# Scoring both head groups of a chunk at one point between the feed-forward products

## The chip, the cores and the metric

The kernel runs on one core of one Trainium2 chip. The metric is the device time in microseconds of one execution. Three executions of the kernel before took 1727.46, 1728.37 and 1730.7 us, so their median is 1728.37 us.

## What is computed

An attention whose keys and values are averaged over groups of 8 positions is followed by two feed-forward layers, all in fp32. Cut to what matters:

```python
B, H, S, D = 8, 8, 576, 64            # 72 pooled keys per head
k_p, v_p = mean of k, v over 8 neighbouring positions
attn = softmax(q @ k_p.T / sqrt(D))
x = (attn @ v_p), heads side by side   # 4608 tokens x 512
h = x @ w_in1;  g = piecewise quadratic of h;  x2 = g @ w_out1    # 512 -> 2048 -> 512
h = x2 @ w_in2; g = h - tanh(h);               y  = g @ w_out2
```

## The kernel before

The 4608 tokens are cut into nine blocks of 512. Layer 1 is run over blocks 0 to 8 and layer 2 over blocks 9 to 17 of `block_body`. Every large product is made to fp32 accuracy from three fp32r matmuls: each operand is held as a rounded high part and a remainder (`x_hi`, `x_lo`, `win_hi`, `win_lo`, `g_hi`, `g_lo`, and so on), and high*high, high*low and low*high are added up.

A block has 16 steps `s`. In step `s` TensorE (PE) makes `second_product(s)` (12 matmuls, L460, into the four banks of `acc_ps`) and then `first_product(s + 3)` (12 matmuls, L452, into one bank of `h_ps` or, once in a block, of `att_ps`). VectorE (DVE) and ScalarE (ACT) turn the 512 columns of a first product into `g_hi` and `g_lo`: `clip` (DVE, L731), `bend` (ACT, L605), `gate` (DVE, L737), `round_gate` (ACT, L613), `split_gate` (DVE, L726). The last raises `g_split`, for which PE waits ahead of `second_product` and, since a bank is used again, ahead of `first_product`.

The attention of block n + 1 is woven into the layer-1 steps of block n, for n + 1 from 1 to 8. Two PSUM banks, `att_ps` and `score_ps`, serve it. The places where PE leaves the products for it are called points here: one lies between the two products of a step, the other at its end. There is

- `scores` (L476, plain fp32): for each chunk of query rows and each of two groups of four heads, one unit of two matmuls (the profile records four). A block of 512 tokens holds four chunks of 128 rows. Where the boundary between two batch elements falls inside a chunk (blocks 1, 3, 5 and 7) that chunk is cut into two of 64 rows, and there are five. Chunk c is scored in step c + 2: head group 0 at the middle of the step into `att_ps`, head group 1 at its end into `score_ps`. Each unit waits on `shift_done` for the unit before the last to have left its bank.
- the softmax of a unit: `find_max` (DVE, L782), `shift` (DVE, L791), `exponent` (ACT, L630); for the chunk, `sum_rows` (DVE, L799), `add_eps`, `invert` (L810) and `normalise` (GpSimd, POOL, L413 and L420). On DVE, head group 0 stands at the end of a step; head group 1 stands in the next step, between `clip` and `gate`.
- `turn` (L487, fp32 transposes, four or five per turn): five turns, in steps 9 (middle and end), 10, 12 and 13; each is rounded on ACT (`round_turn`) and split on DVE (`split_turn`, L818 and L823).
- `mix` (L496 and L497, fp32r): four mixes, in steps 11 (end), 13, and two in 14, the results of which become `x_hi` and `x_lo` of the next block (`round_x1`, `split_x1`, L828).

So a block with five chunks has 17 points, one with four has 15. The order of the work on each engine is written out by hand: each engine's stream has its own `block_body`. In block 0, ACT also rounds weights (`round_w`) at the end of steps 0 to 4, and POOL splits the last two pieces of weights (`split_w`, L425) after the last `normalise`, while DVE has `place_v` (L761, L765) in step 8.

Of the kernel before, what the change touches and what calls it, by code (L numbers as in the profile page):

```python
# [27 lines left out]
GROUPS = 2  # L28
# [72 lines left out]
def build(nc, qT, kT, v, w_in1, w_out1, w_in2, w_out2, yT):  # L101
    with ExitStack() as ctx:
# [343 lines left out]
        def _(pe):  # L446
# [54 lines left out]
            def attention(n, s, late):  # L501
                units = GROUPS * len(chunks(n))
                k = 2 * (s - 2) + int(late)
                if 0 <= k < units:
                    scores(n, k)
                if s == 9 and not late:
                    pe.wait_ge(tail_done, before(n + 1))
                    turn(n, TAIL_TURN, att_ps)
                if s == 9 and late:
                    pe.wait_ge(norm_done, before(n + 1))  # L510
                    turn(n, 1, score_ps)
                if s == 10 and not late:

                    pe.wait_ge(turn_split, TURNS * n + 1)
                    turn(n, 2, att_ps)
                if s == 11 and late:
# [3 lines left out]
                if s == 12 and not late:  # L520
# [3 lines left out]
                if s == 13 and not late:  # L524
# [4 lines left out]
                if s == 14 and not late:  # L529
# [5 lines left out]
            def block_body(blk, layer, att=None, refill=None):  # L535
                t0 = FT * blk
                x = (blk - BLOCKS) % 2
                for s in range(FT):
# [4 lines left out]
                    if att is not None:  # L543
                        attention(att, s, late=False)
# [9 lines left out]
                    if att is not None:  # L554
                        attention(att, s, late=True)
# [45 lines left out]
        def _(act):  # L601
# [55 lines left out]
            def block_body(blk, layer, att=None, steps_w=None, layer_w=None):  # L657
                t0 = FT * blk
                for s in range(FT):
                    ahead = 1 if blk + 1 < BLOCKS else 2  # L660
                    if att is not None and s == 10:
                        round_turn(att, 1, score_ps)
# [13 lines left out]
                    if att is not None:  # L676
                        nch = len(chunks(att))
                        if 0 <= s - 3 < nch:
                            exponent(att, s - 3, 1)
                        if 0 <= s - 2 < nch:  # L680
                            exponent(att, s - 2, 0)
                        if s == 9:
                            if att < BATCH:
                                round_v(att)
                            round_turn(att, 0, att_ps)
                        if s == 10:
# [36 lines left out]
        def _(dve):  # L723
# [113 lines left out]
            def block_body(blk, layer, att=None):  # L837
                t0 = FT * blk
                nch = len(chunks(att)) if att is not None else 0
                for s in range(FT):  # L840
# [5 lines left out]
                    if att is not None and s == 10:  # L846
                        split_turn(att, 1, score_ps)
# [7 lines left out]
                    if s + 2 < FT or blk + 1 < 2 * BLOCKS:  # L855
# [7 lines left out]
                        if 0 <= s - 3 < nch:  # L863
                            find_max(att, s - 3, 1)
                            shift(att, s - 3, 1)
                        gate(t0 + s + 2, (s + 2) % FT, now)
                    if 0 <= s - 2 < nch:
                        find_max(att, s - 2, 0)
                        shift(att, s - 2, 0)
                    if 0 <= s - 3 < nch:  # L870
                        sum_rows(att, s - 3)
                    if att is not None:
# [8 lines left out]
                        if s == 9:  # L881
                            split_turn(att, 0, att_ps)
                        if s == 10:
# [71 lines left out]
```

## Time and profile before

| | us |
|---|---|
| median of three runs | 1728.37 |
| the profiled execution, its own time | 1728.9 |
| its span, first to last instruction | 1727.2 |
| PE busy | 1691.2 (98%) |
| DVE busy | 783.0 (45%) |
| ACT busy | 499.2 (29%) |
| POOL busy | 190.3 (11%) |

The mean granted TensorE clock of the span is 0.992 of full speed. Busy times are unions of the instructions' spans on an engine. A matmul's recorded span is longer than its share of the stream, since matmuls are pipelined; what one costs is read from the distance between starts.

### The profile page before, as it was taken

To read this page: it belongs to the slowest core of one execution; us is meant where nothing else is said; L and a number is where in the kernel's file an instruction comes from. 1 tells how busy PE (TensorE), PEld (TensorE's weight loads), DVE (VectorE), ACT (ScalarE), POOL (GpSimd) and SP (SyncE) were. 2 spreads that over 40 slices of the span, in tenths; PEclk is the share of its full clock that TensorE was granted. 3 is DMA by queue.
4 is the path that set the end of the run, shared out by engine and by line. 5 is a ranking of instruction groups with operands and counts; after the bars stand their busy time and mean duration, and the time that the engine had idled before them with its cause. 6 is when DMAs were issued, how large, how long until landed. Compare 5 with 4: busy or idle time off the path is not lost.

```text
span 1727.2 us, 17969 instructions
## 1 busy us (share of the span) xinstructions
PE 1691.2 (98%) x7688; PEld 1396.1 (81%) x7688; DVE 783.0 (45%) x1225; ACT 499.2 (29%) x824; POOL 190.3 (11%) x141
## 2 busy tenths in 40 slices
PE   3989999999999999999999999999999999999998
PEld 3778887888878888788888888888888888888887
DVE  6675657566564747545444232323232323232322
ACT  3522232323323233222334222222222222222221
POOL 4730202011030202101034100000000000000000
PEclk8999999999999999999999999999999999999999
DMA  9101121020202102010124010101010101010000
GB/s 315 56 28 49 38 76 38 28 86 28 76 10 77 37 28 86 1 49 1 49 88 156 1 50 0 50 0 49 0 50 1 49 1 45 5 37 13 25 1 25
DMA packets 40208, 77.71 MB, mean 45 GB/s; under 512 B 3264, under 2 KB 3264, under 8 KB 40128
## 3 DMA queue, kind: packets, MB, share of 16 engines
q1 hardware_dynamic: 40128, 76.56, 13.1%
q8 instruction: 60, 0.98, 0.2%
q14 instruction: 20, 0.16, 0.0%
HBM read 57.67 MB, written 18.87 MB: 44 GB/s over the span
## 4 chain that ended last, share of the span: by engine, by line
PE 97%; DVE 1%; POOL 1%; SPq 1%; DMA 0%; ACT 0%; issue 0%; POOLq 0%
PE acc_ps L460 45%; PE h_ps L452 33%; PE att_ps L452 7%; PE score_ps L452 6%; PE score_ps L496 1%; PE score_ps L476 1%; PE att_ps L476 1%; PE att_ps L487 1%; DVE stage L765 1%; PE att_ps L496 0%; PE score_ps L497 0%; SPq L290 0%; DMA v_raw<-v 0%; POOL v_raw L397 0%; POOL prob L420 0%; PE score_ps L487 0%
## 5 line engine op out<-in xcount | busy, mean ns | idle before, releaser
L460 PE MATMUL acc_ps<-g_hi,wout_hi 128*128 128x512 f32 x1152 | 454.6, 395 | 0.0
L460 PE MATMUL acc_ps<-g_hi,wout_lo 128*128 128x512 f32 x1152 | 449.1, 390 | 0.0
L460 PE MATMUL acc_ps<-g_lo,wout_hi 128*128 128x512 f32 x1152 | 448.7, 390 | 0.0
L452 PE MATMUL h_ps<-x_hi,win_hi 128*128 128x512 f32 x828 | 330.1, 399 | 5.8 <-DVE g_lo L726 4.3
L452 PE MATMUL h_ps<-x_hi,win_lo 128*128 128x512 f32 x828 | 323.9, 391 | 0.0
L452 PE MATMUL h_ps<-x_lo,win_hi 128*128 128x512 f32 x828 | 323.5, 391 | 0.0
L737 DVE TENSOR_TENSOR h_ps<-h_ps,bent 128x512 f32<-128x512 f32 x207 | 144.4, 697 | 269.3 <-ACT bent L609 206.1
L460 PEld LDWEIGHTS acc_ps<-g_hi,wout_lo 128*128 128x128 f32 x1152 | 216.2, 188 | 46.1
L460 PEld LDWEIGHTS acc_ps<-g_hi,wout_hi 128*128 128x128 f32 x1152 | 216.3, 188 | 44.8 <-issue 1.6
L460 PEld LDWEIGHTS acc_ps<-g_lo,wout_hi 128*128 128x128 f32 x1152 | 216.5, 188 | 43.3
L726 DVE TENSOR_TENSOR g_lo<-h_ps,g_hi 128x512 fp32r<-128x512 f32 x207 | 143.0, 691 | 127.2 <-ACT g_hi L613 126.4
L605 ACT ACTIVATE bent<-bent 128x512 f32<-128x512 f32 x144 | 91.0, 632 | 346.9 <-DVE bent L731 345.9
L452 PEld LDWEIGHTS h_ps<-x_hi,win_hi 128*128 128x128 f32 x828 | 156.2, 189 | 38.9 <-POOL wout_lo L425 4.6
L452 PEld LDWEIGHTS h_ps<-x_hi,win_lo 128*128 128x128 f32 x828 | 156.0, 188 | 33.8
L452 PEld LDWEIGHTS h_ps<-x_lo,win_hi 128*128 128x128 f32 x828 | 156.2, 189 | 30.9
L613 ACT CAST g_hi<-h_ps 128x512 fp32r<-128x512 f32 x207 | 120.7, 583 | 102.5 <-DVE h_ps L737 102.5
L731 DVE TENSOR_SCALAR bent<-h_ps 128x512 f32<-128x512 f32 x135 | 92.9, 688 | 107.2 <-PE h_ps L452 105.2
L609 ACT ACTIVATE bent<-h_ps 128x512 f32<-128x512 f32 x72 | 43.1, 598 | 218.5 <-PE h_ps L452 218.5
L737 DVE TENSOR_TENSOR att_ps<-att_ps,bent 128x512 f32<-128x512 f32 x45 | 31.5, 700 | 122.8 <-ACT bent L609 116.5
L397 POOL TENSOR_TENSOR stage<-stage 128x1536 f32<-128x1536 f32 (+1 forms) x14 | 37.5, 2675 | 431.6 <-DMA stage<-v 431.1
L452 PE MATMUL att_ps<-x_hi,win_hi 128*128 128x512 f32 x180 | 70.0, 389 | 0.0
L452 PE MATMUL att_ps<-x_lo,win_hi 128*128 128x512 f32 x180 | 70.0, 389 | 0.0
(128 smaller groups left out, 1525.8 us busy)
## 6 DMA issues: line engine op xcount, KB each, us to landing
stage<-kT SPq DMA_DIRECT2D x16, 576.0 KB, 4.8
q_sb<-qT SPq DMA_DIRECT2D x9, 1024.0 KB, 4.9
x2T_scratch<-out_sb SPq DMA_DIRECT2D x9, 1024.0 KB, 4.2
x_lo<-x2T_scratch SPq DMA_DIRECT2D x9, 1024.0 KB, 7.3
yT<-out_sb SPq DMA_DIRECT2D x9, 1024.0 KB, 5.1
win_raw<-w_in SPq DMA_DIRECT2D x8, 1024.0 KB, 6.0
wout_raw<-w_out SPq DMA_DIRECT2D x8, 1024.0 KB, 7.8
stage<-v SPq DMA_DIRECT2D x7, 1024.0 KB, 5.8
```

The costliest lines, as they stand in the source:

```text
L397: nc.gpsimd.tensor_tensor(raw[:, :, 0:width], raw[:, :, 0:width], raw[:, :, width:2 * width], ALU.add).then_inc(v_halved, 1)
L452: last = nc.tensor.matmul(h_bank(j, layer), w[:, c, j * P:(j + 1) * P], x_[:, c, :], start=(c == 0 and i == 0), stop=(c == KT - 1 and i == 2))
L460: last = nc.tensor.matmul(acc_ps[:, m, :], w[:, j, m * P:(m + 1) * P], g[:, j % GRING, :], start=(j == 0 and i == 0), stop=(j == FT - 1 an ...
L476: last = nc.tensor.matmul(score_bank(n, k)[0:rows, e * 2 * KEYS:(e + 1) * 2 * KEYS], q_sb[:, p, first:first + rows], k_diag[:, b % 2, p, : ...
L487: last = nc.tensor.transpose(bank[:, first:first + rows], cols, ident[0:rows, 0:rows])
L496: nc.tensor.matmul(bank[:, at_], w[:, b % 2, p, :], x[:, p % PRING, at_], start=(i == 0), stop=False)
L605: nc.scalar.activation(bent[:, j % 2, :], bent[:, j % 2, :], ACT.Square, bias=0.5, scale=0.5).then_inc(bent_done, 1)
L609: nc.scalar.activation(bent[:, j % 2, :], h_bank(j, 2), ACT.Tanh).then_inc(bent_done, 1)
L613: nc.scalar.copy(g_hi[:, j % GRING, :], h_bank(j, layer)).then_inc(g_hi_done, 1)
L726: nc.vector.tensor_tensor(g_lo[:, j % GRING, :], h_bank(j, layer), g_hi[:, j % GRING, :].bitcast(F32), ALU.subtract).then_inc(g_split, 1)
L731: nc.vector.tensor_scalar(bent[:, j % 2, :], h_bank(j, 1), 1.0, -1.0, ALU.min, ALU.max).then_inc(clip_done, 1)
L737: nc.vector.tensor_tensor(h, h, bent[:, j % 2, :], ALU.max if layer == 1 else ALU.subtract).then_inc(gate_done, 1)
```

## The change

`attention` is called once in a step, between the two products, and no longer at the step's end. Both head groups of a chunk are scored there, one behind the other. The turn of pair 0 (turn 1) follows the tail turn in the middle of step 9, and `mix` 0 stands ahead of turn 3 in the middle of step 12. A block of five chunks now has 10 points, one of four chunks 9. On DVE, `find_max` and `shift` of head group 1 stand directly behind those of head group 0, at the end of the same step, and `split_turn` 1 directly behind `split_turn` 0 in step 9; on ACT the same holds for `exponent` and `round_turn`. Banks, semaphores and the instructions themselves are the same. In the changed kernel the lines of DVE's functions lie 7 lower: L719 is `split_gate`, L724 `clip`, L730 `gate`, L775 `find_max`, L784 `shift`.

```diff
--- before.py
+++ after.py
@@ -498,35 +498,32 @@
                                             stop=True)
                 last.then_inc(mixed, 1)
 
-            def attention(n, s, late):
-                units = GROUPS * len(chunks(n))
-                k = 2 * (s - 2) + int(late)
-                if 0 <= k < units:
-                    scores(n, k)
-                if s == 9 and not late:
+            def attention(n, s):
+                if 0 <= s - 2 < len(chunks(n)):
+                    for g in range(GROUPS):
+                        scores(n, GROUPS * (s - 2) + g)
+                if s == 9:
                     pe.wait_ge(tail_done, before(n + 1))
                     turn(n, TAIL_TURN, att_ps)
-                if s == 9 and late:
                     pe.wait_ge(norm_done, before(n + 1))
                     turn(n, 1, score_ps)
-                if s == 10 and not late:
+                if s == 10:
 
                     pe.wait_ge(turn_split, TURNS * n + 1)
                     turn(n, 2, att_ps)
-                if s == 11 and late:
+                if s == 12:
                     if n < BATCH:
                         pe.wait_ge(v_split, n + 1)
                     mix(n, 0, score_ps)
-                if s == 12 and not late:
 
                     pe.wait_ge(turn_split, TURNS * n + 3)
                     turn(n, 3, att_ps)
-                if s == 13 and not late:
+                if s == 13:
                     pe.wait_ge(x1_split, PAIRS * n + 1)
                     mix(n, 1, score_ps)
                     pe.wait_ge(turn_split, TURNS * n + 4)
                     turn(n, 4, att_ps)
-                if s == 14 and not late:
+                if s == 14:
                     pe.wait_ge(x1_split, PAIRS * n + 2)
                     mix(n, 2, score_ps)
                     pe.wait_ge(turn_split, TURNS * n + 5)
@@ -541,7 +538,7 @@
                         pe.wait_ge(w_split, refill + 2 * (s // WCH) + 2)
                     second_product(s)
                     if att is not None:
-                        attention(att, s, late=False)
+                        attention(att, s)
                     j = s + LAG
                     if j < FT:
                         if refill is not None and j % WCH == 0:
@@ -551,8 +548,6 @@
                         if layer == 1 and j >= 5:
                             pe.wait_ge(g_split, t0 + j - 1)
                         first_product(j, layer, x)
-                    if att is not None:
-                        attention(att, s, late=True)
 
                 if blk + 1 < 2 * BLOCKS:
                     if att is not None:
@@ -658,8 +653,6 @@
                 t0 = FT * blk
                 for s in range(FT):
                     ahead = 1 if blk + 1 < BLOCKS else 2
-                    if att is not None and s == 10:
-                        round_turn(att, 1, score_ps)
                     if s + 1 < FT or blk + 1 < 2 * BLOCKS:
                         round_gate(t0 + s + 1, (s + 1) % FT, layer if s + 1 < FT else ahead)
                     if att is not None and s == 13:
@@ -675,14 +668,14 @@
                         bend(t0 + s + 2, (s + 2) % FT, layer if s + 2 < FT else ahead)
                     if att is not None:
                         nch = len(chunks(att))
-                        if 0 <= s - 3 < nch:
-                            exponent(att, s - 3, 1)
                         if 0 <= s - 2 < nch:
                             exponent(att, s - 2, 0)
+                            exponent(att, s - 2, 1)
                         if s == 9:
                             if att < BATCH:
                                 round_v(att)
                             round_turn(att, 0, att_ps)
+                            round_turn(att, 1, score_ps)
                         if s == 10:
                             round_turn(att, 2, att_ps)
                         if s == 12:
@@ -843,8 +836,6 @@
                         split_gate(t0 + s + 1, (s + 1) % FT, layer if s + 1 < FT else ahead)
                     if 0 <= s - 4 < nch:
                         add_eps(att, s - 4)
-                    if att is not None and s == 10:
-                        split_turn(att, 1, score_ps)
                     if s == 14:
                         if att is not None:
                             split_x1(att, 1, score_ps)
@@ -860,13 +851,12 @@
                             invert(att, s - 4)
                         if att is not None and s == 13:
                             split_x1(att, 0, score_ps)
-                        if 0 <= s - 3 < nch:
-                            find_max(att, s - 3, 1)
-                            shift(att, s - 3, 1)
                         gate(t0 + s + 2, (s + 2) % FT, now)
                     if 0 <= s - 2 < nch:
                         find_max(att, s - 2, 0)
                         shift(att, s - 2, 0)
+                        find_max(att, s - 2, 1)
+                        shift(att, s - 2, 1)
                     if 0 <= s - 3 < nch:
                         sum_rows(att, s - 3)
                     if att is not None:
@@ -880,6 +870,7 @@
                                 split_v(att)
                         if s == 9:
                             split_turn(att, 0, att_ps)
+                            split_turn(att, 1, score_ps)
                         if s == 10:
                             split_turn(att, 2, att_ps)
                         if s == 12:
```

The order of PE around the first scoring point of a 64-row chunk in block 2 (the attention of block 3), before. L460 is `second_product`, L476 `scores`, L452 `first_product`:

```order
L460 MATMUL acc_ps<-g_hi,wout_lo 128x512
L476 MATMUL att_ps<-k_diag,q_sb 64x144 [waits shift_done]
L476 MATMUL att_ps<-k_diag,q_sb 64x144
L452 MATMUL h_ps<-x_hi,win_hi 128x512 [waits g_split]
L452 MATMUL h_ps<-x_lo,win_hi 128x512
```

and with the change:

```order
L460 MATMUL acc_ps<-g_hi,wout_lo 128x512
L476 MATMUL att_ps<-k_diag,q_sb 64x144 [waits shift_done]
L476 MATMUL att_ps<-k_diag,q_sb 64x144
L476 MATMUL score_ps<-k_diag,q_sb 64x144 [waits shift_done]
L476 MATMUL score_ps<-k_diag,q_sb 64x144
L452 MATMUL h_ps<-x_hi,win_hi 128x512 [waits g_split]
L452 MATMUL h_ps<-x_lo,win_hi 128x512
```

The unit of `score_ps`, which stood behind the twelve matmuls of L452, has moved ahead of them.

The order of DVE in one scoring step of block 0 (the attention of block 1), before, from one `split_gate` (L726) to the next. L731 is `clip`, L782 and L791 are `find_max` and `shift`, L737 is `gate`, L799 `sum_rows`, L805 and L810 the reciprocal of the sum:

```order
L726 TENSOR_TENSOR g_lo<-h_ps,g_hi 128x512 [waits g_hi_done]
L805 TENSOR_SCALAR row_sum<-row_sum 64x8 [waits sum_done]
L731 TENSOR_SCALAR bent<-h_ps 128x512 [waits h_done]
L810 RECIPROCAL row_rcp<-row_sum 64x8 [waits eps_done]
L782 TENSOR_REDUCE row_max<-score_ps 64x4 [waits scores_done]
L791 TENSOR_TENSOR prob<-score_ps,row_max 64x288 [waits max_done]
L737 TENSOR_TENSOR h_ps<-h_ps,bent 128x512 [waits bent_done]
L782 TENSOR_REDUCE row_max<-att_ps 128x4 [waits scores_done]
L791 TENSOR_TENSOR prob<-att_ps,row_max 128x288 [waits max_done]
L799 TENSOR_REDUCE row_sum<-prob 64x8 [waits exp_done]
L726 TENSOR_TENSOR g_lo<-h_ps,g_hi 128x512 [waits g_hi_done]
```

and with the change:

```order
L719 TENSOR_TENSOR g_lo<-h_ps,g_hi 128x512 [waits g_hi_done]
L798 TENSOR_SCALAR row_sum<-row_sum 64x8 [waits sum_done]
L724 TENSOR_SCALAR bent<-h_ps 128x512 [waits h_done]
L803 RECIPROCAL row_rcp<-row_sum 64x8 [waits eps_done]
L730 TENSOR_TENSOR h_ps<-h_ps,bent 128x512 [waits bent_done]
L775 TENSOR_REDUCE row_max<-att_ps 128x4 [waits scores_done]
L784 TENSOR_TENSOR prob<-att_ps,row_max 128x288 [waits max_done]
L775 TENSOR_REDUCE row_max<-score_ps 128x4 [waits scores_done]
L784 TENSOR_TENSOR prob<-score_ps,row_max 128x288 [waits max_done]
L792 TENSOR_REDUCE row_sum<-prob 64x8 [waits exp_done]
L719 TENSOR_TENSOR g_lo<-h_ps,g_hi 128x512 [waits g_hi_done]
```

The pair on `score_ps` has left the place between `clip` and `gate` and now stands between the pair on `att_ps` and the row sums, ahead of the next `split_gate`.

## Rows read from the trace of the kernel before

**Rows 1.** The page's first section: busy time of each engine, share, instructions.
```profile
PE 1691.2 (98%) x7688; PEld 1396.1 (81%) x7688; DVE 783.0 (45%) x1225; ACT 499.2 (29%) x824; POOL 190.3 (11%) x141
```
**Rows 2.** PE's waits: waiting line, releaser, us in total, times, longest.
```profile
PE h_ps L452 <- DVE g_lo L726: 4.3, 1, 4.3
```
**Rows 3.** The chain of waits, a stretch of layer 2: start us, us, what.
```profile
1017.36 8.16 PE acc_ps L460 x36
```
**Rows 4.** Timeline of PE, a 128-row chunk: start us, us, instruction, count.
```profile
300.15 0.65 PE L476 MATMUL att_ps<-k_diag,q_sb 128*128 128x144 f32 x4
300.54 0.49 PE L452 MATMUL h_ps<-x_hi,win_hi 128*128 128x512 f32 x1
...
303.41 0.65 PE L476 MATMUL score_ps<-k_diag,q_sb 128*128 128x144 f32 x4
```
**Rows 5.** Timeline of PE, a 64-row chunk.
```profile
279.24 0.70 PE L476 MATMUL att_ps<-k_diag,q_sb 128*64 128x144 f32 x4
...
282.86 0.70 PE L476 MATMUL score_ps<-k_diag,q_sb 128*64 128x144 f32 x4
```
**Rows 6.** Timeline of PE, scores of block 0 ahead of all products.
```profile
14.03 1.88 PE L476 MATMUL acc_ps<-k_diag,q_sb 128*128 128x144 f32 x14
15.74 0.41 PE L476 MATMUL att_ps<-k_diag,q_sb 128*128 128x144 f32 x2
```
**Rows 7.** Timeline of PE, turns 0 and 1 with four chunks, then with five.
```profile
216.63 0.60 PE L487 MATMUL att_ps<-ident,prob_tail 128*128 128x128 f32 x4
...
219.81 0.60 PE L487 MATMUL score_ps<-ident,prob 128*128 128x128 f32 x4
...
317.55 0.91 PE L487 MATMUL att_ps<-ident,prob_tail 128*128 128x128 f32 x5
...
321.06 0.91 PE L487 MATMUL score_ps<-ident,prob 128*128 128x128 f32 x5
```
**Rows 8.** Timeline of DVE and POOL in block 0, steps 8 and 9.
```profile
104.27 9.47 DVE L765 TENSOR_TENSOR stage<-v_sum,own_tail 128x256 f32<-128x256 f32 x2
...
103.76 5.06 POOL L425 TENSOR_TENSOR win_lo<-win_raw,win_hi 128x2048 fp32r<-128x2048 f32 x1
108.78 4.68 POOL L425 TENSOR_TENSOR wout_lo<-wout_raw,wout_hi 128x2048 fp32r<-128x2048 f32 x1
```
**Rows 9.** Timeline of PE, turn 1 of block 0 behind its longest wait.
```profile
119.33 0.63 PE L452 MATMUL h_ps<-x_hi,win_lo 128*128 128x512 f32 x1
119.89 0.81 PE L487 MATMUL score_ps<-ident,prob 64*128 64x64 f32 x5
120.45 0.48 PE L460 MATMUL acc_ps<-g_hi,wout_hi 128*128 128x512 f32 x1
```
**Rows 10.** Windows: us; busy PE, PEld, DVE, ACT, POOL (count); PEclk; DMA.
```profile
115.00:119.00 4.00, 4.00 (x11) 3.08 (x10) 2.96 (x6) 2.54 (x4) 0.00 (x0) 0.50 0.00 0
```
**Rows 11.** Timeline of DVE, a scoring step of block 2 [idle before <-releaser].
```profile
300.83 0.46 DVE L782 TENSOR_REDUCE row_max<-att_ps 128x4 f32<-128x288 f32 x1 [1.53 <-PE att_ps L476]
301.33 0.46 DVE L791 TENSOR_TENSOR prob<-att_ps,row_max 128x288 f32<-128x288 f32 x1
...
302.77 0.69 DVE L726 TENSOR_TENSOR g_lo<-h_ps,g_hi 128x512 fp32r<-128x512 f32 x1 [0.32 <-ACT g_hi L613]
...
303.60 0.69 DVE L731 TENSOR_SCALAR bent<-h_ps 128x512 f32<-128x512 f32 x1
...
305.14 0.69 DVE L737 TENSOR_TENSOR h_ps<-h_ps,bent 128x512 f32<-128x512 f32 x1
```
**Rows 12.** Timeline of ACT: a step of block 0, then the one of rows 11.
```profile
80.83 1.89 ACT L617 CAST wout_hi<-wout_raw 128x2048 fp32r<-128x2048 f32 x1
82.62 0.57 ACT L613 CAST g_hi<-h_ps 128x512 fp32r<-128x512 f32 x1
...
301.82 0.45 ACT L630 ACTIVATE prob<-prob 128x288 f32<-128x288 f32 x1 [2.65 <-DVE prob L791]
302.17 0.57 ACT L613 CAST g_hi<-h_ps 128x512 fp32r<-128x512 f32 x1
```

## The prediction

> **What bounds the kernel now.** Read the engines first: TensorE (PE) is busy for 98% of the span, VectorE 45%, ScalarE 29%, GpSimd 11% [rows 1]. Then PE's waits: inside the blocks there is a single one, 4.3 us for a `g_lo` in block 0 [rows 2]; the others lie ahead of the first product. So wherever attention is woven in, PE never waits, and the time is the sum of what PE's stream costs. The chain of waits gives the pace of that stream: 36 products in 8.16 us, 0.2267 us each, 2.72 us for twelve and 5.44 us for a step [rows 3]. Anything above that between two points is the price of the point.
>
> **What a scoring point costs.** For 128 rows the head group 0 unit starts at 300.15 and the group 1 unit at 303.41, with twelve products between: 3.26 - 2.72 = 0.54 us per point [rows 4]. For 64 rows it is 282.86 - 279.24 - 2.72 = 0.90 us [rows 5]. The work is the same four matmuls of 144 columns, so the price of the point must be split into what the matmuls cost and what entering and leaving costs. Block 0's first scores stand one behind the other: 14 starts from 14.03 to 15.74, 0.122 us each, and the count runs on from an `acc_ps` bank into `att_ps` without a step [rows 6]. Four at that pace are 0.49 us. A 128-row point therefore has a fixed part of 0.54 - 0.49 = 0.05 us, a 64-row point 0.90 - 0.49 = 0.41 us. The large one goes with the shape: the row says 128*64 instead of 128*128, and the products around it are 128*128.
>
> The Trainium skill (TensorE: Matmul & The Clock Gate, Back-to-back issue gap) gives about 81 ns per pair of weight load and matmul at 128 columns; an estimate with it would put four matmuls at 0.32 us, the fixed parts at 0.22 and 0.58 us and the whole gain near 12 us. The rows of this kernel show 0.122 us for this fp32 form, and the row decides.
>
> **The change on PE, part by part.**
>
> *Scores.* The number of matmuls stays; one fixed part per chunk goes. The eight blocks with attention have 5, 4, 5, 4, 5, 4, 5, 4 chunks, 36 in all, of which the four cut ones give 8 with 64 rows and 28 with 128. 28 x 0.05 + 8 x 0.41 = 1.4 + 3.3 = 4.7 us. Bounds: 1.4 us if each 64-row unit keeps its own price, and 4.7 us at the other end, since one entering and leaving per chunk stays.
>
> *Turns 0 and 1.* A turn costs 219.81 - 216.63 - 2.72 = 0.46 us with four chunks and 321.06 - 317.55 - 2.72 = 0.79 us with five [rows 7]. The extra of the five is inside the turn (64-row pieces stand between 128-row ones), so joining two turns brings no equal shapes together and does not save it. No row shows two turns joined; I take the small fixed part of a score point, 0.05 us, for seven blocks: 0.3 us, bounds 0 and 0.7.
>
> *Mix 0 and turn 3.* A mix is made of the same fp32r matmuls as the products. Again no more than the fixed part of the turn can go: eight times 0.03 to 0.05, taken as 0.3 us, bounds 0 and 0.4.
>
> *Turn 1 of block 0.* Here PE waits. DVE's `place_v` (L765) takes 9.47 us for two instructions while GpSimd splits weights in two pieces of 5.06 and 4.68 us; DVE comes free as GpSimd ends [rows 8]. `first_product(12)` waits for the `g_lo` behind that, and turn 1 comes only after this product. With the change turn 1 stands ahead of it and runs in PE's idle time. Behind the product it cost, from 119.33 + 0.43 (a product at the slow clock) = 119.76 to 120.45, 0.7 us [rows 9]; I take 0.7, bounds 0 and 1. The wait itself stays: GpSimd starts the weight pieces after the last normalise, which hangs on DVE's step 8 as before, and nothing in that step has moved. The whole arrangement only comes earlier, together with PE.
>
> Sum on PE: 4.7 + 0.3 + 0.3 + 0.7 = 6.0 us.
>
> **What the change adds in waits.** *DVE and ScalarE in scoring steps.* Before, `find_max` and `shift` of head group 1 lay between `clip` and `gate`, where DVE waits for ScalarE's square anyway. Now they stand ahead of the next `split_gate`, for which PE waits. Take the loop from rows: max to shift 0.50, shift itself 0.46, the second max and shift up to its end-of-pair exponent 0.50 + 0.49 (shift at 301.33 to exponent at 301.82), exponent to `round_gate` 0.35, to `split_gate` 0.60 (302.17 to 302.77), to `clip` 0.83, to `gate` 1.54, `gate` 0.69 [rows 11, 12]. Sum 5.96 us, on the high side, since the 1.54 still holds the moved pair's place. A PE step with both units is 5.44 + 0.54 + 0.49 = 6.47 us. Before, DVE stood idle 1.53 us in such a step waiting for the scores [rows 11]; 0.5 us of that is left, and PE does not wait. What is late next is only `g_lo`, by about 1 us, and it is ready at 302.77 + 0.69 = 303.46 while PE reads it at 303.41 + 0.54 + 2.72 = 306.67: a lead of 3.2 us, of which 2.2 remain.
>
> *Block 0.* In its first three scoring steps ScalarE also rounds a weight piece between exponent and `round_gate`, 1.79 us more (80.83 to 82.62) [rows 12]. The loop is then up to 7.7 us against steps of 6.83 us (two with 64 rows) and 6.47 us. The lead is used up: 0.9 + 0.9 + 1.2 = 3.0 us against about 3.2. I cost this at nothing, with 0.5 us as the far bound; the fourth step has no weight piece and catches up.
>
> *Others.* Step 9's new wait on the normalised probabilities, the second unit's wait on `shift_done`, and the later mix 0 all have microseconds to spare: with the loop above, the last shift of a chunk is done some 4 us before the next chunk's point. Loads and stores hang on the same events. ScalarE and DVE do the same work, hidden by PE.
>
> **The sum.** The profiled execution took 1728.9 us; less 6.0 gives 1722.9. The median of the runs is 1728.37, so the forecast for the median is **1722.4 us**, 0.35% less. A difference under 0.2%, 3.5 us, can hardly be told from none here.
>
> **Rivals.** *The switch is paid per unit.* If the 0.41 us belongs to each 64-row unit (its first weight load waits, whatever ran before) and not to the change of shape, 8 x 0.36 = 2.9 us of the gain is missing: 1725.3 us, within 0.2%. For it: rows 6 are all of 128 rows. Against it: the four matmuls in a unit share one such price already, and turns show extra time only where shapes alternate. The Trainium skill (TensorEngine Tiling, Key Properties) says that changing the tiling mode drains TensorE, not that a further tile does; it sides with the forecast. Chance 0.10.
>
> *The clock stays up.* After the 4.3 us wait PE ran at 0.50 of full speed, 1.2 GHz [rows 10], so twelve products took 0.43 instead of 0.23 us: 2.4 us. Turn 1 now fills 0.8 us of that idle time. If that keeps the clock at 2.4 GHz, the time is 1720.0 us. The Trainium skill (TensorE: Matmul & The Clock Gate, Part 4) says that transposes don't count as activity for the clock, which would leave the 2.4 us where they are; no row here can tell. Chance 0.08.
>
> *Slower: the softmax loop becomes the bound.* The place is the moved `find_max` and `shift` of head group 1, ahead of `split_gate`. It decides from a loop of 6.47 us on; the lead of 2.2 us a block covers a little more. At 7.5 us in all 36 steps (a second pair and exponent as dear as block 0's weight rounding) it would cost 36 x 1.0 - 8 x 2.2 = 18 us less the 6.0: 1741 us. Against it stands the sum of rows, 5.96, which holds the largest value of each. Chance 0.04.
>
> *A part of the gain is eaten by short waits*, block 0's above all, or by a fixed part that is smaller than 0.05: 1723.5 to 1725. Chance 0.08. The forecast itself, 1721 to 1724, has the remaining 0.70.
>
> **Numbers.** Faster by over 0.2% (below 1724.9): 0.70 + 0.08 + most of the last case, 0.84. Within 0.2%: the switch case and the rest, 0.12. Slower: 0.04. The range for 8 in 10 takes in the clock case and the switch case: 1719.6 to 1725.6.
>
> **What would show it.** In the changed profile a 128-row point should cost 1.03 us and a 64-row one 1.39; 64-row points at 1.8 mean the switch rival. PE's waits should still hold one of some 3.5 us for `g_lo` in block 0, and no others in the blocks; turn 1 of block 0 should lie ahead of it, and the window behind it show 0.50 (or 1.00, the clock rival). Repeated waits of PE on L719 in the scoring steps would make the forecast wrong.

## The result, and the profile of the changed kernel

Ten executions of the changed kernel have a median of 1723.76 us (1722.97 to 1725.62), ten of the kernel before, on the same chip, 1728.77 us (1727.05 to 1730.7). The ratio is 0.9971, 95% interval 0.9962 to 0.998: 5.0 us less. The profiled execution took 1723.25 us with a span of 1721.5 us, 5.7 us less than the span before.

The page's first section, changed kernel:

```profile
PE 1685.5 (98%) x7688; PEld 1397.9 (81%) x7688; DVE 781.2 (45%) x1225; ACT 498.7 (29%) x824; POOL 190.2 (11%) x141
```

The counts are those of [rows 1]: nothing was removed, 5.7 us of PE's busy time is gone. First the timeline of PE in the changed kernel (start us, us, instruction, count): two points of 64 rows, then two of 128.

```profile
277.71 0.70 PE L476 MATMUL att_ps<-k_diag,q_sb 128*64 128x144 f32 x4
278.26 0.65 PE L476 MATMUL score_ps<-k_diag,q_sb 128*64 128x144 f32 x4
...
284.50 0.70 PE L476 MATMUL att_ps<-k_diag,q_sb 128*64 128x144 f32 x4
...
291.20 0.65 PE L476 MATMUL att_ps<-k_diag,q_sb 128*128 128x144 f32 x4
291.69 0.65 PE L476 MATMUL score_ps<-k_diag,q_sb 128*128 128x144 f32 x4
...
297.68 0.65 PE L476 MATMUL att_ps<-k_diag,q_sb 128*128 128x144 f32 x4
```

A step holds 24 products, 5.44 us at the pace of [rows 3]. A joined 64-row point costs 284.50 - 277.71 - 5.44 = 1.35 us (two cost 1.80 by [rows 5]), a joined 128-row point 297.68 - 291.20 - 5.44 = 1.04 us (two cost 1.08 by [rows 4]). The second unit starts 0.55 us behind the first at 64 rows and 0.49 us at 128.

The same view, step 9 and the middle of step 10 with five chunks:

```profile
315.04 0.90 PE L487 MATMUL att_ps<-ident,prob_tail 128*128 128x128 f32 x5
315.78 0.90 PE L487 MATMUL score_ps<-ident,prob 128*128 128x128 f32 x5
316.44 0.48 PE L452 MATMUL h_ps<-x_hi,win_hi 128*128 128x512 f32 x1
...
322.00 0.90 PE L487 MATMUL att_ps<-ident,prob 128*128 128x128 f32 x5
...
333.65 0.25 PE L496 MATMUL score_ps<-probT_hi,v_hi 128*128 128x192 f32 x1
```

Turns 0 and 1 together cost 322.00 - 315.04 - 5.44 = 1.52 us, 0.06 less than two of 0.79 [rows 7]. The turn at 322.00 stands alone and costs 333.65 - 322.00 - 48 x 0.2267 = 0.77 us.

PE's waits in the blocks (waiting line, releaser, us in total, times, longest):

```profile
PE h_ps L452 <- DVE g_lo L719: 5.3, 2, 3.6
```

There are two where [rows 2] show one; PE's other waits end by 42.02 us, where the first product starts. Timeline of PE in block 0, at both places (in brackets: idle before, releaser):

```profile
83.98 0.65 PE L476 MATMUL att_ps<-k_diag,q_sb 128*128 128x144 f32 x4
84.47 0.65 PE L476 MATMUL score_ps<-k_diag,q_sb 128*128 128x144 f32 x4
86.76 0.47 PE L452 MATMUL h_ps<-x_hi,win_hi 128*128 128x512 f32 x1 [1.64 <-DVE g_lo L719]
...
92.33 0.65 PE L476 MATMUL att_ps<-k_diag,q_sb 128*128 128x144 f32 x4
...
109.78 0.81 PE L487 MATMUL att_ps<-ident,prob_tail 64*128 64x64 f32 x5
110.52 0.81 PE L487 MATMUL score_ps<-ident,prob 64*128 64x64 f32 x5
114.94 0.47 PE L452 MATMUL h_ps<-x_hi,win_hi 128*128 128x512 f32 x1 [3.62 <-DVE g_lo L719]
```

The second wait is the old one, 0.7 us shorter, with turn 1 now ahead of it. The first, in step 5, is new: from the first score to the next product it is 86.76 - 83.98 = 2.78 us, where 0.98 us would do (twice 0.49). The whole point costs 92.33 - 83.98 - 5.44 = 2.91 us where another costs 1.04, so the wait is worth 1.9 us. What DVE and GpSimd did just before (their timelines, changed kernel):

```profile
77.03 0.69 DVE L719 TENSOR_TENSOR g_lo<-h_ps,g_hi 128x512 fp32r<-128x512 f32 x1 [2.13 <-ACT g_hi L608]
77.64 1.81 DVE L798 TENSOR_SCALAR row_sum<-row_sum 64x8 f32<-64x8 f32 x1
79.36 0.67 DVE L724 TENSOR_SCALAR bent<-h_ps 128x512 f32<-128x512 f32 x1
...
85.92 0.69 DVE L719 TENSOR_TENSOR g_lo<-h_ps,g_hi 128x512 fp32r<-128x512 f32 x1 [2.13 <-ACT g_hi L608]
...
74.00 5.42 POOL L397 TENSOR_TENSOR stage<-stage 128x1536 f32<-128x1536 f32 x2
...
104.20 5.06 POOL L425 TENSOR_TENSOR win_lo<-win_raw,win_hi 128x2048 fp32r<-128x2048 f32 x1
109.21 4.69 POOL L425 TENSOR_TENSOR wout_lo<-wout_raw,wout_hi 128x2048 fp32r<-128x2048 f32 x1
```

`add_eps` (L798) adds 1e-9 to 64 x 8 numbers. It lasts 1.81 us and ends at 79.45, where GpSimd's two halvings of values end (74.00 + 5.42 = 79.42). All forty of it, and the fourteen `place_v` (first, median and last number: shortest, median and longest ns), by line:

```profile
L798 DVE TENSOR_SCALAR row_sum<-row_sum x40: 152/160/1807, 18.1 to 797.1; 128x8 f32<-128x8 f32 x32, 64x8 f32<-64x8 f32 x8
...
L758 DVE TENSOR_TENSOR stage<-v_sum,own_tail x14: 410/416/4825, 104.7 to 707.5; 128x256 f32<-128x256 f32 x14
```

The reading is that GpSimd held this instruction up until it was done itself (called a hold below), and everything behind it (`clip`, `bend`, `gate`, and the `g_lo` at 85.92) came as much later. The kernel before has the same instruction at the same place, in its DVE timeline:

```profile
76.72 0.36 DVE L805 TENSOR_SCALAR row_sum<-row_sum 64x8 f32<-64x8 f32 x1
```

There GpSimd's halving ended at 77.06 and the next did not catch it. But holds are nothing new, as the same line of the kernel before shows, over all its forty:

```profile
L805 DVE TENSOR_SCALAR row_sum<-row_sum x40: 152/161/2077, 17.4 to 802.1; 128x8 f32<-128x8 f32 x32, 64x8 f32<-64x8 f32 x8
```

In each of the blocks 0 to 6 one `add_eps` of that kernel was held, for 0.36 to 2.08 us, and each came free as one of GpSimd's halvings ended; PE waited for none of them. What is new is that one meets a PE without a lead. Windows of the changed kernel behind the long wait (window; us; busy PE, PEld, DVE, ACT, POOL; PEclk; DMA):

```profile
115.00:118.00 3.00, 3.00 (x8) 2.39 (x9) 1.96 (x4) 2.58 (x5) 0.00 (x0) 0.55 0.00 0
119.00:121.00 2.00, 2.00 (x11) 1.61 (x10) 1.96 (x4) 0.00 (x0) 0.00 (x0) 1.00 0.54 123
```

The clock is at 1.2 GHz again at first, as in [rows 10], and back at 2.4 GHz by 119.

The span's 5.7 us can be put together from the rows, each summed over its blocks: scores 28 x 0.04 + 8 x 0.45 = 4.7; turns 0 and 1 in the blocks without waits about 0.4; mix 0 with turn 3 about 0.3; the long wait and turn 1, 114.94 - 109.78 = 5.16 us here, worth 1.65 us with the slow products behind it; less 1.9 for the new wait; 0.4 because this execution's first product began earlier (42.02 against 42.44 us), which no part of the change explains. That makes 5.6 us.

### The profile page after: what moved, and what is told of

It is laid out like the page before. It is cut to its first block, busy times and chain, and to the rows that moved or that the text cites. A ratio compares the mean times of both kernels' runs of the same rounds, so it can differ in the third digit from the quotient of the medians.

```text
span 1721.5 us, 17969 instructions
## 1 busy us (share of the span) xinstructions
PE 1685.5 (98%) x7688; PEld 1397.9 (81%) x7688; DVE 781.2 (45%) x1225; ACT 498.7 (29%) x824; POOL 190.2 (11%) x141
## 4 chain that ended last, share of the span: by engine, by line
PE 94%; DVE 2%; ACT 1%; POOL 1%; SPq 1%; DMA 0%; issue 0%; POOLq 0%
PE acc_ps L460 44%; PE h_ps L452 32%; PE att_ps L452 7%; PE score_ps L452 6%; PE score_ps L496 1%; PE att_ps L487 1%; PE att_ps L476 1%; PE score_ps L476 1%; DVE stage L758 1%; PE att_ps L496 0%; PE score_ps L497 0%; SPq L290 0%; DMA v_raw<-v 0%; DVE g_lo L719 0%; POOL v_raw L397 0%; DVE k_diag L746 0%
## 5 line engine op out<-in xcount | busy, mean ns | idle before, releaser
L460 PE MATMUL acc_ps<-g_hi,wout_hi 128*128 128x512 f32 x1152 | 449.1, 390 | 0.0
L460 PE MATMUL acc_ps<-g_hi,wout_lo 128*128 128x512 f32 x1152 | 448.4, 389 | 0.0
L460 PE MATMUL acc_ps<-g_lo,wout_hi 128*128 128x512 f32 x1152 | 448.2, 389 | 0.0
L452 PE MATMUL h_ps<-x_hi,win_hi 128*128 128x512 f32 x828 | 329.6, 398 | 6.7 <-DVE g_lo L719 5.3
L452 PE MATMUL h_ps<-x_hi,win_lo 128*128 128x512 f32 x828 | 323.6, 391 | 0.0
L452 PE MATMUL h_ps<-x_lo,win_hi 128*128 128x512 f32 x828 | 323.1, 390 | 0.0
L730 DVE TENSOR_TENSOR h_ps<-h_ps,bent 128x512 f32<-128x512 f32 x207 | 144.7, 699 | 291.5 <-ACT bent L604 206.2
L460 PEld LDWEIGHTS acc_ps<-g_lo,wout_hi 128*128 128x128 f32 x1152 | 216.4, 188 | 44.8
L460 PEld LDWEIGHTS acc_ps<-g_hi,wout_lo 128*128 128x128 f32 x1152 | 216.2, 188 | 44.7
L460 PEld LDWEIGHTS acc_ps<-g_hi,wout_hi 128*128 128x128 f32 x1152 | 216.2, 188 | 44.6
L719 DVE TENSOR_TENSOR g_lo<-h_ps,g_hi 128x512 fp32r<-128x512 f32 x207 | 142.7, 690 | 110.4 <-ACT g_hi L608 110.2
L452 PEld LDWEIGHTS h_ps<-x_hi,win_hi 128*128 128x128 f32 x828 | 156.1, 189 | 40.0 <-POOL wout_lo L425 3.8
L452 PEld LDWEIGHTS h_ps<-x_hi,win_lo 128*128 128x128 f32 x828 | 155.8, 188 | 33.7
L452 PEld LDWEIGHTS h_ps<-x_lo,win_hi 128*128 128x128 f32 x828 | 155.9, 188 | 30.9
L724 DVE TENSOR_SCALAR bent<-h_ps 128x512 f32<-128x512 f32 x135 | 92.6, 686 | 101.6 <-PE h_ps L452 101.5
L730 DVE TENSOR_TENSOR att_ps<-att_ps,bent 128x512 f32<-128x512 f32 x45 | 31.5, 699 | 122.9 <-ACT bent L604 116.6
L452 PE MATMUL att_ps<-x_hi,win_hi 128*128 128x512 f32 x180 | 70.0, 389 | 0.0
L452 PE MATMUL att_ps<-x_lo,win_hi 128*128 128x512 f32 x180 | 70.0, 389 | 0.0
```

Of the source, the lines that this page charges most:

```text
L452: last = nc.tensor.matmul(h_bank(j, layer), w[:, c, j * P:(j + 1) * P], x_[:, c, :], start=(c == 0 and i == 0), stop=(c == KT - 1 and i == 2))
L460: last = nc.tensor.matmul(acc_ps[:, m, :], w[:, j, m * P:(m + 1) * P], g[:, j % GRING, :], start=(j == 0 and i == 0), stop=(j == FT - 1 an ...
L719: nc.vector.tensor_tensor(g_lo[:, j % GRING, :], h_bank(j, layer), g_hi[:, j % GRING, :].bitcast(F32), ALU.subtract).then_inc(g_split, 1)
L724: nc.vector.tensor_scalar(bent[:, j % 2, :], h_bank(j, 1), 1.0, -1.0, ALU.min, ALU.max).then_inc(clip_done, 1)
L730: nc.vector.tensor_tensor(h, h, bent[:, j % 2, :], ALU.max if layer == 1 else ALU.subtract).then_inc(gate_done, 1)
```

## The experiments

Two theories stood after the result. **A**: PE now spends what the points cost by shape (0.41 us for entering and leaving 64 rows, which is a change of shape), and the only loss is `add_eps`, held by GpSimd, in block 0. **B**: the softmax chain of both head groups at the end of a step is what delays `g_lo`, so the merged order on DVE and ScalarE is at fault, or the points' gains come from elsewhere. All runs are timed in five rounds beside the kernel before. Resolution is about 0.1%, 2 us, so a part of 1 us is read from the traces, and the times only have to agree with it. The runs with wide pieces, the first with GpSimd's pieces moved and the first of the two with everything together were made on another chip, where the kernel before took 1729.2 us; for the others it took 1728.5 to 1728.8 us. A difference between runs on the two chips can be off by this 0.6 us.

**Without `add_eps`, in the changed kernel.** The reciprocal follows the sum directly.

```diff
-                dve.wait_ge(eps_done, before(n) + c + 1)
+                dve.wait_ge(sum_done, before(n) + c + 1)
...
-                    if 0 <= s - 4 < nch:
-                        add_eps(att, s - 4)
```

> The changed kernel without the addition of 1e-9 to the row sums (the DVE instruction L798 is left out everywhere; a row sum is at least 1, so the quotient stays the same). In the changed kernel PE waits 1.64 us for g_lo in the fifth step of block 0 (count from 0), and one L798 there lasts 1.81 us instead of 0.15, ending with a GpSimd instruction that halves v. Theory A (GpSimd holds this small instruction up, and all behind it on DVE comes late): the wait falls to 0.2 us or less and the time by about 1.7 us, to 1722.0. Theory B (the softmax loop with ScalarE's weight rounding is too long for PE in block 0, whatever GpSimd does): the wait stays above 1 us and the time within 0.5 us of the changed kernel, 1723.8.

Measured 1722.52 us (ratio 0.9965, 0.9953 to 0.9978), 1.2 us less than the changed kernel, which is within the resolution of the 1.7 us expected and of none. PE's waits, then its timeline at the same point of step 5:

```profile
PE h_ps L452 <- DVE g_lo L719: 3.6, 1, 3.6
```

```profile
85.09 0.65 PE L476 MATMUL score_ps<-k_diag,q_sb 128*128 128x144 f32 x4
85.67 0.47 PE L452 MATMUL h_ps<-x_hi,win_hi 128*128 128x512 f32 x1
```

From the second unit to the product it is 0.58 us, where it was 86.76 - 84.47 = 2.29. The wait is gone with the held instruction, and it is the trace that shows it, not the time.

**The same in the kernel before.** The edit is the same, in `before`.

> The kernel before without the addition of 1e-9 to the row sums. In its trace the same small instruction is held up too (2.08 us at most), but PE has only one wait in the blocks, for another reason. Theory A: what this instruction costs is hidden there, and only the merged kernel, whose loop has lost its lead, pays for it: no difference to the kernel before, 1728.6, within 0.5. Theory D (the addition costs time in any kernel, so the 1.2 us that its removal brought has nothing to do with the merged points): about 1727.4.

Measured 1729.31 us against 1728.52 (1.0006, 0.9997 to 1.0014): no gain. The forty instructions cost nothing by themselves; what costs is being held at the one place where the lead is used up.

**The old order on DVE and ScalarE.** PE's points stay joined; head group 1's maximum and shift go back between `clip` and `gate`, its exponent behind them.

```diff
+                        if 0 <= s - 3 < nch:
+                            find_max(att, s - 3, 1)
+                            shift(att, s - 3, 1)
                         gate(t0 + s + 2, (s + 2) % FT, now)
...
                         shift(att, s - 2, 0)
-                        find_max(att, s - 2, 1)
-                        shift(att, s - 2, 1)
```

> The changed kernel with the softmax of head group 1 put back to where it was on DVE and ScalarE (between clip and gate of the next step); PE's points stay merged. Both theories of the first experiment have the wait in step 5 of block 0 vanish, since the loop is about 1 us shorter: about 1722.0. Against it: the second unit's scores now wait for a shift that is done only some 0.8 us ahead of the point; if that is too tight, PE shows waits on L784 in most scoring steps and the time is above 1725. The price of a point on PE stays 1.04 and 1.35 us.

Measured 1723.09 us (0.9967, 0.9955 to 0.9979), no difference that the times can tell. The step-5 wait is gone here too. In step 4 the second unit starts 78.31 - 77.56 = 0.75 us behind the first instead of 0.49, held up by a `shift`. `add_eps` of step 4, in DVE's timeline:

```profile
76.08 0.68 DVE L799 TENSOR_SCALAR row_sum<-row_sum 64x8 f32<-64x8 f32 x1
```

It came 1.6 us earlier than in the changed kernel and was held for 0.5 us only. So two things differ here, the lead and the hold. The lead alone would have done: the `g_lo` of step 5 is ready at 82.50 + 0.69 = 83.19, its product starts at 85.34, and a hold of 1.81 us instead of 0.68 would have taken 1.1 of these 2.15 us. Theory B is half right for that one spot. The old order is no better elsewhere, since PE waits there for one `shift` only, 0.2 us.

**One half of the change at a time.** First scores alone: turn 1 and `mix` 0 go back to the end of steps 9 and 11, with their rounding and splitting.

```diff
+            def attention_late(n, s):
+                if s == 9:
+                    pe.wait_ge(norm_done, before(n + 1))
+                    turn(n, 1, score_ps)
+                if s == 11:
+                    if n < BATCH:
+                        pe.wait_ge(v_split, n + 1)
+                    mix(n, 0, score_ps)
```

> Only the scores are merged (with their softmax order); turns and mixes stay at the points of the kernel before. Theory A: 28 x 0.04 + 8 x 0.45 = 4.7 us gained, 1.9 us lost again in the wait of block 0: 2.9 us under the kernel before, about 1725.9. If the price of a shape switch were the only thing, 4.7 less: 1724.0.

Then turns and mix alone: the scores of head group 1 go back to the end of the step, and their softmax to its old place.

```diff
-                    for g in range(GROUPS):
-                        scores(n, GROUPS * (s - 2) + g)
+                    scores(n, GROUPS * (s - 2))
...
+                    if att is not None and 0 <= s - 2 < len(chunks(att)):
+                        scores(att, GROUPS * (s - 2) + 1)
```

> Only turns 0 and 1 and mix 0 with turn 3 are merged; the scores and their softmax stay as before. From the traces: turns 0.4 us, mixes 0.3 us, and in block 0 turn 1 inside PE's long wait, 0.8 us and perhaps 0.8 us more if the slow clock ends earlier: 1.5 to 2.3 us under the kernel before, 1726.5 to 1727.3. The gains of this run and of the one with the scores alone should add up to that of the whole change, 5.0 us.

Measured 1726.03 us for the first (0.9985, 0.9976 to 0.9993) and 1726.81 us for the second (0.9989, 0.998 to 0.9998): 2.6 and 1.8 us less than before, 4.4 us together against 5.0 for the whole. Their waits, one row from each kernel:

```profile
PE h_ps L452 <- DVE g_lo L725: 6.0, 2, 4.3
```

```profile
PE h_ps L452 <- DVE g_lo L721: 3.6, 1, 3.6
```

The new wait comes with the joined scores and the shorter long wait with the moved turn. Joined scores are worth 4.7 - 1.9 = 2.8 us, the rest 0.7 + 1.65 = 2.3 us at most by the rows above, and both times agree within the resolution.

**Is it the shape?** The 64-row chunks in the middle of a block are scored with 128 rows (the next rows lie behind them and are overwritten or unused), so that no shape changes.

```diff
                 first, rows, b = chunks(n)[c]
+                if n > 0 and first + P <= T:
+                    rows = P
```

> The changed kernel, but a 64-row chunk is scored with all 128 rows from its first row on (the rows too many are computed and never read); only the last chunk of block 7, whose rows end with the block, stays at 64. Theory A (the dear part of a 64-row point is the change of shape from 128*128 to 128*64 and back, paid once per entering and leaving): seven points fall from 1.35 to 1.04 us, 2.2 us in all, 1721.6. Theory C (64-row chunks cost more for another reason, such as their place at the batch boundary): they stay at 1.35 us and the time at 1723.8.

Timeline of PE, the places of the two 64-row points:

```profile
280.03 0.65 PE L478 MATMUL att_ps<-k_diag,q_sb 128*128 128x144 f32 x4
...
286.51 0.65 PE L478 MATMUL att_ps<-k_diag,q_sb 128*128 128x144 f32 x4
```

286.51 - 280.03 - 5.44 = 1.04 us, the price of a 128-row point: 0.31 us less a point, for twice the rows. Seven of the eight points are wide now, since one 64-row chunk ends with its block and stays as it was: 2.2 us. The price is that of the change of shape, not of the 64-row matmuls: joined, the second unit of 64 rows added 1.35 - 0.90 = 0.45 us, no more than four matmuls at the pace of [rows 6]. (By the Trainium skill, TensorEngine Tiling, Key Properties, a change of tiling mode makes TensorE drain; the trace agrees that the change costs time, and adds the size.) Yet the time was 1723.76 us (0.9967, 0.9955 to 0.998), where 1723.76 - 2.2 = 1721.6 was due. Its waits, the timeline of PE at the first, and the window behind it:

```profile
PE h_ps L452 <- DVE g_lo L721: 5.9, 2, 3.6
```

```profile
83.20 0.65 PE L478 MATMUL att_ps<-k_diag,q_sb 128*128 128x144 f32 x4
...
86.59 0.47 PE L452 MATMUL h_ps<-x_hi,win_hi 128*128 128x512 f32 x1 [2.25 <-DVE g_lo L721]
...
93.75 0.65 PE L478 MATMUL att_ps<-k_diag,q_sb 128*128 128x144 f32 x4
```

```profile
89.00:91.00 2.00, 2.00 (x6) 1.54 (x6) 1.83 (x4) 1.20 (x3) 0.00 (x0) 0.50 0.00 0
```

PE came 0.6 us sooner to the held `g_lo`, waited 2.25 us for it instead of 1.64, and the clock was at 1.2 GHz behind that wait, which it had not been behind 1.64 us. The point cost 93.75 - 83.20 - 5.44 = 5.11 us instead of 2.91, so all of the 2.2 us went back. What is taken from PE ahead of a hold is only a longer wait, and here a slow stretch on top.

**The transposes wide as well.** The same line in `turn`.

```diff
+                    if n > 0 and first + P <= T:
+                        rows = P
```

> As the run with wide scores, and the transposes of 64-row chunks are made with 128 rows too (the columns too many are overwritten by the next chunk's transpose). Theory A: a turn with five chunks falls from 0.79 to about 0.58 us, since shapes no longer alternate in it; blocks 1, 3 and 5, five turns each, 3.2 us and a little in block 7: 5.4 us under the changed kernel, 1718.4. Theory C: turns stay at 0.79 us, time as with wide scores alone.

Measured 1720.24 us (0.9951, 0.9938 to 0.9963). Timeline of PE, the single turn and the mix behind it:

```profile
322.65 0.71 PE L491 MATMUL att_ps<-ident,prob 128*128 128x128 f32 x5
...
334.12 0.25 PE L500 MATMUL score_ps<-probT_hi,v_hi 128*128 128x192 f32 x1
```

334.12 - 322.65 - 10.88 = 0.59 us where it was 0.77: 0.18 us in each of the fifteen turns that are now wide throughout (five keep one narrow piece), 2.7 us. The time is 3.5 us below the run before it, which is the same within the resolution, but 1.8 us above the 1718.4 expected: the expectation left out the first point, where PE waits 2.29 us here and the clock falls as in the run before. The shape change inside a five-chunk turn, which the prediction left standing, was a real price.

**GpSimd's weight pieces earlier.** The long wait is a hold of the same kind: `place_v` (L758) behind two pieces of 5.06 and 4.69 us. Here each piece follows one of the first two `normalise`, so that GpSimd is free when DVE places the values; `add_eps` is left out as above.

```diff
                 for c in range(len(chunks(n))):
                     normalise(n, c)
-                if n == 1:
-                    split_w(1, 6)
-                    split_w(1, 7)
+                    if n == 1 and c < 2:
+                        split_w(1, 6 + c)
```

> The changed kernel without the addition of 1e-9 (as in the first experiment), and GpSimd splits the last two weight pieces of layer 1 right behind the first and second normalise of block 1's attention instead of behind the last, so that nothing of it runs while DVE has place_v. Theory A (place_v waits for GpSimd's instructions to end): place_v takes 0.8 us for its two last instructions instead of 9.5, PE's wait of 3.6 us and the slow clock behind it go, together 5.4 us: 1717.1 against 1722.5 without the move. If place_v is slow in block 0 for another reason (its first use of the buffer, the loads), the wait stays and so does the time.

Measured 1716.75 us (0.9928, 0.9915 to 0.994). PE waits for no `g_lo` at all. `place_v` by line, then the window from 103 to 125 us:

```profile
L757 DVE TENSOR_TENSOR stage<-v_sum,own_tail x14: 410/413/421, 103.3 to 700.6; 128x256 f32<-128x256 f32 x14
```

```profile
103.00:125.00 22.00, 22.00 (x103) 17.64 (x102) 12.52 (x21) 6.58 (x11) 0.00 (x0) 1.00 0.16 54
```

And the same window of the changed kernel:

```profile
103.00:125.00 22.00, 18.38 (x80) 14.25 (x79) 19.75 (x18) 5.92 (x11) 10.83 (x4) 0.92 0.16 54
```

The longest `place_v` is 421 ns, was 4825; PE starts 103 matmuls in the window instead of 80, at full clock. 23 x 0.2267 = 5.2 us, and 5.8 us less than without `add_eps` alone was measured. Only the place of GpSimd's pieces was changed, so the hold is GpSimd's.

**The same with `add_eps` kept.** Only the edit in `normalise`'s loop.

> The changed kernel with the earlier weight splits on GpSimd, and the addition of 1e-9 kept. The wait of 3.6 us and the slow clock behind it go as in the run without the addition, 5.4 us; the wait of 1.6 us stays, and the later additions now meet GpSimd's weight splits (4.6 us each), so that one or two of them are held up by a microsecond: 1718.4 to 1719.5. At 1716.8 the hold would cost nothing.

Measured 1718.58 us (0.9945, 0.9933 to 0.9958). Its waits, then `add_eps` in its DVE timeline and the moved weight piece in GpSimd's:

```profile
PE h_ps L451 <- DVE g_lo L718: 1.8, 2, 1.6
```

```profile
77.72 1.79 DVE L797 TENSOR_SCALAR row_sum<-row_sum 64x8 f32<-64x8 f32 x1
...
92.05 1.71 DVE L797 TENSOR_SCALAR row_sum<-row_sum 128x8 f32<-128x8 f32 x1
...
89.12 4.60 POOL L425 TENSOR_TENSOR wout_lo<-wout_raw,wout_hi 128x2048 fp32r<-128x2048 f32 x1
```

The wait of step 5 is back, and a second hold at 92.05 costs 0.2 us. This second one shows GpSimd's part in it: in the changed kernel the same instruction took 0.16 us, beside an idle GpSimd; here a weight piece was moved beside it, and it ends at 93.76 as that piece ends at 93.72. So `add_eps` costs 1.8 us beside this edit, as much as the rows of the changed kernel say.

**All together**, with the joined softmax and with the old order of it. The edits are those above.

> Wide scores, wide transposes, no addition of 1e-9 and the earlier weight splits together. The gains lie in different places and should add: 1723.8 - 1.3 - 5.4 - 5.4 = 1711.7 us. If the slow clock or some other stretch of block 0 takes part of it back, it stays above 1714.

> All four edits together (wide scores and transposes, no addition, earlier weight splits) and head group 1's softmax back between clip and gate. PE's 0.5 us wait for g_lo in block 0 should go and a wait for a shift of 0.4 us or less may take its place: 1712.4 to 1712.9, no difference that can be told from the version without it.

Measured 1712.86 us (0.9906, 0.9891 to 0.9921) and 1712.64 us (0.9911, 0.9896 to 0.9926): the two are alike. The first has one wait for `g_lo` left, 0.5 us, the second one of 0.2 us for a `shift`. Both are 11 us below the changed kernel and 16 us, 0.9%, below the kernel before. The wide pieces, priced at 4.9 us above, bring 1716.75 - 1712.86 = 3.9 us here, where no hold takes them back and a wait of 0.5 us is new.

## Why the prediction was right, and where it was off

The forecast was 1722.4 us with a range of 1719.6 to 1725.6; 1723.76 us was measured, and the sign and the main term were right.

- *Scores, 4.7 us*: right in sum and parts. A 128-row point costs 1.04 us (1.03 was said), a 64-row one 1.35 (1.39). The switch rival, 1.8 us a point, is out; the wide scores show that the price goes with the shape.
- *Turns 0 and 1, mix 0 and turn 3, 0.3 us each*: 0.4 and 0.3 us.
- *Turn 1 of block 0, 0.7 us*: PE lost 1.65 us less around the long wait. 0.8 us is turn 1. The other 0.8 us is a shorter stretch at the slow clock, 8 products instead of 12 in these two profiles, and that is luck of the profiled execution as far as the runs tell. What the 24 products behind the long wait take beyond 24 x 0.2267 us differs as much between kernels that all have turn 1 in the gap and wait 3.6 us: 2.4 us in the changed kernel, 2.2 without `add_eps`, 3.0 with turns alone, 3.4 with the old softmax order and with wide scores; it was 3.3 us in the kernel before, without turn 1.
- *Block 0, "I cost this at nothing, with 0.5 us as the far bound"*: this is the step that failed, by its size. It cost 1.9 us. The sum was made from rows of a loop in which no DVE instruction was held. One stood in block 0 already, with 0.36 us instead of 0.15, later blocks held the same instruction for up to 2.08 us, and [rows 8] showed how far a hold can go: 9.47 us for two `place_v`. A bound from those rows would have been 5 us. That the sum said "used up" (3.0 us of 3.2) was right by two errors that cancel. The lead of 3.2 us is that of a step of block 2; in block 0's first scoring step it was 65.15 - 63.42 = 1.7 us. And DVE went round in 7.15 us, not 7.7 (starts of `g_lo`: 62.73, 69.88, 77.03). Without the hold the `g_lo` of step 5 is ready at 84.84 + 0.69 = 85.53, and PE could start its product at 85.09 + 0.49 = 85.58: nothing to spare, so a hold of 1.65 us goes through to PE whole.
- *The clock rival*: it did not come about. With turn 1 in the gap the window behind it still shows 0.55. The Trainium skill (TensorE: Matmul & The Clock Gate, Part 4) says that transposes don't count as activity for the clock. This trace can't tell: behind turn 1 PE still waits 3.62 us, and behind a wait of 2.25 us alone the clock fell too.
- *The softmax loop as the bound*: out. PE has no wait of this kind outside block 0, and the old order of the softmax is no faster (1723.09 and 1712.64 against 1723.76 and 1712.86 us).

The rows of the point on block 0: a `g_lo` and its product in the changed kernel (timelines of DVE and PE), then the `g_lo` of step 5 without `add_eps`.

```profile
62.73 0.69 DVE L719 TENSOR_TENSOR g_lo<-h_ps,g_hi 128x512 fp32r<-128x512 f32 x1
...
65.15 0.50 PE L452 MATMUL h_ps<-x_hi,win_hi 128*128 128x512 f32 x1
```

```profile
84.84 0.69 DVE L719 TENSOR_TENSOR g_lo<-h_ps,g_hi 128x512 fp32r<-128x512 f32 x1 [2.14 <-ACT g_hi L608]
```

The sum was 6.0 us; less 1.9 for the hold it is 4.1 us, and 4.9 with the shorter slow stretch, if the timed executions had it too, which is not shown. 5.0 us were measured, with an interval of 3.5 to 6.6 us, so the times can't tell the two apart.

## What to carry to other kernels

Where one engine sets the time, a saving on it counts only up to the next wait: walk its lead over the producers step by step, and where the lead comes near zero, look at each instruction in front of the awaited one for what else could hold it, not just at its usual duration. Compare the shortest, median and longest duration of each line; a longest that is ten times the median points to a contention, and its remedy (another order on the other engine) may be worth more than the change in hand: 5.8 us here, against 5.0. On TensorE, count the changes of shape, not the matmuls: padding a 64-row piece to 128 rows was cheaper than leaving the shape.

## What the runs showed of the hardware that was not expected

- A small DVE instruction on SBUF can last until GpSimd's running instruction ends: 0.16 us became 1.81 us (64 x 8 numbers beside a halving), 0.41 became 4.83 us (`place_v` beside a weight piece of 5.06 us). A DVE instruction that reads PSUM (`split_gate` at 77.03) lasted its usual 0.69 us beside the same GpSimd work. The Trainium skill (GPSIMD Engine Reference, Specifications) tells of an SBUF interface shared with VectorE, with contention for some forms of VectorE instruction; the trace agrees, and in it the holds last until GpSimd's instruction ends.
- Four matmuls of 64 rows (as the profile counts them) among 128-row ones cost 0.36 us more than four of 128 rows, which do twice the work (0.90 against 0.54 us), and eight in a row 0.31 us more (1.35 against 1.04). A five-chunk transpose turn with 64-row pieces costs 0.18 us more than a wide one.
- Behind a wait of 1.64 us PE went on at 2.4 GHz (three kernels), behind waits of 2.25 and 2.29 us the clock fell to 1.2 GHz (two kernels): 0.6 us more of waiting cost 2.2 us.
